# Seven-tap products of a fused token-mixing and expert kernel, shared anew between VectorE, GpSimd, TensorE and an adding transfer

## The diff under test

VectorE makes its last product (tap 4, `KV - 1`) for the upper half of the chunk's tokens only. GpSimd makes the lower half of that product (`part_product`), for which its weights hold three taps in place of two, and adds to it the lower half of VectorE's fourth product (tap 3); TensorE then transposes only the upper six blocks of tap 3, 66 blocks a chunk. GpSimd's two full products are no longer added on GpSimd, but by a transfer that it issues, which adds one onto the other in SBUF. In the last chunk GpSimd still makes the lower half of the product, but nothing is added, and all blocks are transposed. GpSimd's loop over the chunks is unrolled.

```diff
--- before.py
+++ after.py
@@ -36,6 +36,8 @@
 HALO = K - 1
 JD, JW, JM = J * D, J * H * K, J * M
 KV = 5
+PT = 4
+XP = PT * D // P
 KS = K + 1
 XB = JD // P
 E2 = 2
@@ -149,7 +151,7 @@
         r0 = (top[0] + 31) // 32 * 32
         x_raw, o = at("x_raw", r0, [P, 2, (J + HALO) * D])
         w_raw, o = at("w_raw", o, [P, 2, JW])
-        w_pool, o = at("w_pool", o, [P, 2, J * H, K - KV])
+        w_pool, o = at("w_pool", o, [P, 2, J * H, K - KV + 1])
         dT, o = at("dT", o, [P, 2, P])
         dx, o = at("dx", o, [P, JM])
         cT, o2 = at("cT", r0, [P, 2 * BQ, NT], F32R)
@@ -217,6 +219,7 @@
         w_max, w_sub, w_ex, w_sum, w_rec, w_norm = (sem(n) for n in ("w_max", "w_sub", "w_ex", "w_sum", "w_rec", "w_norm"))
         tap, last_tap = sem("tap"), sem("last_tap")
         pool_tap, pool_last, pool_add = sem("pool_tap"), sem("pool_last"), sem("pool_add")
+        part_tap, part_add = sem("part_tap"), sem("part_add")
         term = sem("term")
         eps_set, phi_set, one_set = sem("eps_set"), sem("phi_set"), sem("one_set")
         w_two, x_ps, xb_ps = sem("w_two"), sem("x_ps"), sem("xb_ps")
@@ -327,6 +330,7 @@
                 sp.dma_start(w_raw[:, par, :], w_d[:, bass.ds(c * JW, JW)]).then_inc(w_in[par], 16)
                 wait_for(sp, last_tap, c - 1)
                 wait_for(sp, pool_last, c - 1)
+                wait_for(sp, part_tap, c - 1)
                 if isinstance(c, int) and c == 0:
                     sp.dma_start(x_raw[:, 0, HALO * D:], x_d[:, 0:J * D]).then_inc(x_in[0], 16)
                     sp.wait_ge(halo_set, 1)
@@ -452,38 +456,48 @@
                 nc.gpsimd.tensor_tensor(v, v, rw[:, :].unsqueeze(2).broadcast_to([P, J * H, K]),
                                         ALU.subtract).then_inc(w_sub, 1)
 
+            def heads(v):
+                return v.rearrange("p (a g) -> p a g", g=G)
+
             def pool_product(c, par, k, dst):
                 if k == KV:
                     pool.wait_ge(x_in[par], 8 * (c - par) + 16)
-                    if isinstance(c, int) and c == 0:
+                    if c == 0:
                         pool.wait_ge(halo_in, 2 * nb * 16)
                     pool.wait_ge(w_two, c + 1)
                     wait_for(pool, x_ps, NB * (c - 1))
                 else:
-                    wait_for(pool, pool_add, c)
+                    wait_for(pool, pool_add, 16 * c)
                 t = K - 1 - k
-                xs = x_raw[:, par, t * D:t * D + JD].rearrange("p (a g) -> p a g", g=G)
+                xs = heads(x_raw[:, par, t * D:t * D + JD])
                 ws = w_pool[:, par, :, t:t + 1].broadcast_to([P, J * H, G])
-                nc.gpsimd.tensor_tensor(prod[:, dst, :].rearrange("p (a g) -> p a g", g=G), xs, ws, ALU.mult).then_inc(pool_tap if k == KV else pool_last, 1)
+                nc.gpsimd.tensor_tensor(heads(prod[:, dst, :]), xs, ws, ALU.mult).then_inc(pool_tap if k == KV else pool_last, 1)
+
+            def part_product(c, par):
+                t = K - KV
+                wait_for(pool, term, KV * c)
+                xs = heads(x_raw[:, par, t * D:(t + PT) * D])
+                ws = w_pool[:, par, 0:PT * H, t:t + 1].broadcast_to([P, PT * H, G])
+                nc.gpsimd.tensor_tensor(heads(prod[:, KV - 1, 0:PT * D]), xs, ws, ALU.mult).then_inc(part_tap, 1)
 
             def sums(c, par, last):
                 pool_product(c, par, KV, KV + par)
                 if not last:
                     w_shift(c + 1, 1 - par)
                 pool_product(c, par, KV + 1, KV + 2)
-                if last:
-                    return
-                pool.wait_ge(pool_tap, c + 1)
-                pool.wait_ge(pool_last, c + 1)
-                nc.gpsimd.tensor_tensor(prod[:, KV + par, :], prod[:, KV + par, :], prod[:, KV + 2, :], ALU.add).then_inc(pool_add, 1)
-
-            sums(0, 0, False)
-            sums(1, 1, False)
-            with pool.Fori(2, C - 3, 2) as c:
-                sums(c, 0, False)
-                sums(c + 1, 1, False)
-            sums(C - 2, 0, False)
-            sums(C - 1, 1, True)
+                if not last:
+                    pool.wait_ge(pool_tap, c + 1)
+                    pool.wait_ge(pool_last, c + 1)
+                    nc.gpsimd.dma_start(prod[:, KV + par, :], prod[:, KV + 2, :], accum_op=ALU.add).then_inc(pool_add, 16)
+                part_product(c, par)
+                if not last:
+                    pool.wait_ge(part_tap, c + 1)
+                    pool.wait_ge(tap, (KV - 1) * (c + 1))
+                    nc.gpsimd.tensor_tensor(prod[:, KV - 1, 0:PT * D], prod[:, KV - 1, 0:PT * D], prod[:, KV - 2, 0:PT * D],
+                                            ALU.add).then_inc(part_add, 1)
+
+            for c in range(C):
+                sums(c, c % 2, c == C - 1)
 
             def cut(q, n):
 
@@ -778,8 +792,8 @@
 
         @block.tensor
         def _(pe):
-            def add_term(c, src, first, last):
-                for n in range(XB):
+            def add_term(c, src, first, last, lo=0):
+                for n in range(lo, XB):
                     if first and n % 4 == 0:
                         wait_for(pe, xT_sb, NB * (c - 1) + n // 4 + 1)
                     mm = nc.tensor.matmul(p_conv[n // 4][:, n % 4 * P:(n % 4 + 1) * P], prod[:, src, n * P:(n + 1) * P],
@@ -795,10 +809,14 @@
                     pe.wait_ge(tap, (KV - 1) * c + k + 1)
                 else:
                     pe.wait_ge(last_tap, c + 1)
-                add_term(c, k, k == 0, k == KV - 1 and final(c))
+                    if final(c):
+                        pe.wait_ge(part_tap, c + 1)
+                    else:
+                        pe.wait_ge(part_add, c + 1)
+                add_term(c, k, k == 0, k == KV - 1 and final(c), XP if k == KV - 2 and not final(c) else 0)
 
             def pool_term(c, par):
-                pe.wait_ge(pool_add, c + 1)
+                pe.wait_ge(pool_add, 16 * (c + 1))
                 add_term(c, KV + par, False, True)
 
             def pool_products(c, par):
@@ -1145,12 +1163,12 @@
 
             def w_norms(c, par):
                 dve.wait_ge(w_rec, c + 1)
-                wait_for(dve, pool_last, c - 1)
+                wait_for(dve, part_tap, c - 1)
                 e = taps(w_exp[:, par, :], KS)
 
                 def first_taps():
-                    nc.vector.tensor_tensor(w_pool[:, par], e[:, :, 0:K - KV], p_wr.unsqueeze(2).broadcast_to([P, J * H, K - KV]),
-                                            ALU.mult).then_inc(w_two, 1)
+                    nc.vector.tensor_tensor(w_pool[:, par], e[:, :, 0:K - KV + 1],
+                                            p_wr.unsqueeze(2).broadcast_to([P, J * H, K - KV + 1]), ALU.mult).then_inc(w_two, 1)
 
                 start = isinstance(c, int) and c == 0
                 if not start:
@@ -1168,10 +1186,13 @@
                 elif k == 1 and isinstance(c, int) and c == 0:
                     dve.wait_ge(halo_in, 2 * nb * 16)
                 wait_for(dve, term, KV * (c - 1) + k + 1)
+                if k == KV - 2:
+                    wait_for(dve, part_add, c)
                 t = K - 1 - k
-                xs = x_raw[:, par, t * D:t * D + JD].rearrange("p (a g) -> p a g", g=G)
-                ws = p_w5[:, :, t - (K - KV):t - (K - KV) + 1].broadcast_to([P, J * H, G])
-                nc.vector.tensor_tensor(prod[:, k, :].rearrange("p (a g) -> p a g", g=G), xs, ws, ALU.mult).then_inc(tap if k < KV - 1 else last_tap, 1)
+                j = PT if k == KV - 1 else 0
+                xs = x_raw[:, par, (t + j) * D:t * D + JD].rearrange("p (a g) -> p a g", g=G)
+                ws = p_w5[:, j * H:, t - (K - KV):t - (K - KV) + 1].broadcast_to([P, (J - j) * H, G])
+                nc.vector.tensor_tensor(prod[:, k, j * D:].rearrange("p (a g) -> p a g", g=G), xs, ws, ALU.mult).then_inc(tap if k < KV - 1 else last_tap, 1)
 
             def chunk_max(c):
 
```

## The computation

```python
# x: (4, 3584, 192), weight_gen: (4, 3584, 8 heads, 7 taps), all float32
w = np.exp(weight_gen - np.max(weight_gen, axis=-1, keepdims=True))
w = w / (np.sum(w, axis=-1, keepdims=True) + 1e-09)
x_pad = np.concatenate([zeros(B, 6, D), x], axis=1)
x_unf = x_pad[:, idx, :].reshape(B, S, 7, 8, 24)       # idx[s, k] = s + k
out = np.einsum('bshk,bskhg->bshg', w, x_unf)          # the taps' products, summed
...                                                    # then _moe_ref and _moe2_ref
```

## The kernel as it stood

| what | before |
|---|---|
| median of 3 runs | 526.11 us |
| profiled execution, own time | 525.92 us |
| its span in the trace | 524.1 us |
| TensorE busy | 509.3 us (97%) |
| VectorE busy | 407.0 us (78%) |
| GpSimd busy | 222.2 us (42%) |
| ScalarE busy | 277.6 us (53%) |

### One profiled run, no edit

One profiled execution on the slowest core, in us unless ns is written; L12 is line 12 of the kernel. 1 busy time (PEld: TensorE's weight loads), 2 busy tenths in 40 slices (PEclk: granted clock), 3 DMA queues, 4 the chain that ended last, 5 costly groups with the idle time before them and its releaser, 6 DMA issues.

```text
span 524.1 us, 12531 instructions
## 1 busy us (share of the span) xinstructions
PE 509.3 (97%) x4064; PEld 472.5 (90%) x4064; DVE 407.0 (78%) x829; ACT 277.6 (53%) x612; POOL 222.2 (42%) x215
## 2 busy tenths in 40 slices
PE   6899999999999999999999999999999999999995
PEld 5799998899999658999999999999999999999995
DVE  6999999999998474877667777677776777767764
ACT  2244444444454353666556665556655566555662
POOL 5997888888874030522111521112511122111220
PEclk9999999999999999999999999999999999999999
DMA  8556667766320676140100341000330000100002
GB/s 266 182 186 184 199 223 227 222 207 203 123 106 2 215 227 183 37 136 39 53 30 30 89 117 55 30 30 31 110 121 30 30 31 32 60 30 30 31 30 68
DMA packets 36107, 55.49 MB, mean 106 GB/s; under 512 B 3180, under 2 KB 28972, under 8 KB 34408
## 3 DMA queue, kind: packets, MB, share of 16 engines
q1 hardware_dynamic: 35952, 54.76, 32.6%
q10 hardware_dynamic: 120, 0.28, 0.2%
HBM read 36.68 MB, written 11.01 MB: 91 GB/s over the span
## 4 chain that ended last, share of the span: by engine, by line
PE 89%; DVE 4%; ACT 2%; issue 1%; DMA 1%; POOL 0%; ACTq 0%; SPq 0%; DVEq 0%; POOLq 0%
PE bank L1036 33%; PE bank L785 20%; PE bank L1038 15%; PE bank L1008 11%; PE bank L816 3%; PE bank L827 3%; PE bank L853 2%; ACT xcT L597 1%; DMA w1e<-in_moe_w 1%; DVE prod L1174 1%; DVE logit L1252 1%; DVE rmx L1248 1%; PE bank L1050 1%; PE bank L841 1%; PE bank L843 1%
## 5 line engine op out<-in xcount | busy, mean ns | idle before, releaser
L1036 PE MATMUL bank<-w2s,h_hi 128*128 128x384 f32 x896 | 266.1, 353 | 0.0
L1038 PE MATMUL bank<-w2s,h_lo 128*128 128x192 f32 x896 | 224.2, 250 | 0.0
L1479 DVE SCALAR_TENSOR_TENSOR h_lo<-bank,h_hi 128x512 fp32r<-128x512 f32 x224 | 154.8, 691 | 73.5 <-ACT h_hi L738 60.7
L738 ACT ACTIVATE h_hi<-bank 128x512 fp32r<-128x512 f32 x224 | 135.0, 603 | 118.1 <-PE bank L1008 118.0
L1038 PEld LDWEIGHTS bank<-w2s,h_lo 128*128 128x128 f32 x896 | 170.4, 190 | 9.2
L1036 PEld LDWEIGHTS bank<-w2s,h_hi 128*128 128x128 f32 x896 | 168.9, 188 | 0.0
L528 POOL TENSOR_TENSOR y_all<-y_even 128x192 f32<-128x192 f32 x55 | 32.9, 598 | 228.4 <-ACT y_even L732 228.4
L785 PE MATMUL bank<-ident,prod 128*128 128x128 f32 x1020 | 119.5, 273 | 2.1 <-DVE prod L1174 2.1
L1174 DVE TENSOR_TENSOR prod<-x_raw,bank 128x1536 f32<-128x1536 f32 x70 | 119.8, 1744 | 0.1
L785 PEld LDWEIGHTS bank<-ident,prod 128*128 128x128 f32 x1020 | 111.9, 141 | 8.5 <-issue 4.5
L1008 PE MATMUL bank<-cT,gs 128*128 (+1 forms) x224 | 92.9, 415 | 0.1
(11 more groups left out here) (144 smaller groups left out, 382.1 us busy)
## 6 DMA issues: line engine op xcount, KB each, us to landing
x_raw<-in_x SPq DMA_DIRECT2D x13, 1344.0 KB, 6.1
out<-y_all SPq DMA_DIRECT2D x27, 384.0 KB, 2.4
sw<-in_moe_w SPq DMA_DIRECT2D x8, 768.0 KB, 8.7
cT<-eT_hi SPq DMA_DIRECT2D x32, 112.0 KB, 2.3
cT<-eT_lo SPq DMA_DIRECT2D x32, 112.0 KB, 2.3
w_raw<-in_weight_gen SPq DMA_DIRECT2D x14, 224.0 KB, 8.2
sw2b<-in_moe_w SPq DMA_DIRECT2D x1, 3072.0 KB, 15.9
sw2a<-in_moe_w SPq DMA_DIRECT2D x2, 768.0 KB, 8.3
```

What stands on the lines that cost most here:

```text
L738: nc.scalar.activation(h_hi[:, fc % 4, :], p_h[fc % 2][:, :], ACT.Relu).then_inc(hi_sb, 1)
L1036: nc.tensor.matmul(y_bank(par, s)[:, 0:2 * D], h_hi[:, fc % 4, s * P:(s + 1) * P], w2s[:, fc, :], start=(fc == 0), stop=False)
L1038: mm = nc.tensor.matmul(y_bank(par, s)[:, D:2 * D], h_lo[:, fc % 4, s * P:(s + 1) * P], w2s[:, fc, 0:D], start=False, stop=(fc == FC - 1))
L1479: nc.vector.scalar_tensor_tensor(h_lo[:, fc % 4, :], p_h[fc % 2][:, :], 0.0, h_hi[:, fc % 4, :].bitcast(F32), ALU.max, ALU.subtract).then_ ...
```

## On the chip

The edit cost 0.54% of the run time.

The kernel became slower: 528.28 us median of 12 runs (527.09 to 532.24) against 525.56 us of before (12 runs), a ratio of 1.0054 with a 95% interval of 1.0031 to 1.0078. The profiled execution has a span of 526.7 us, 2.6 us more than the 524.1 us of before.

A forecast was written before the change was run, and what follows sets the result against it. TensorE and VectorE were taken as full: 11.72 us a chunk falls to about 11.0, half the 0.7 us gain is lost to late transfers, likeliest 11.3. So 12 x 0.4 = 5 us gained, 521 us, range 514 to 531.

The forecast's parts named there:

- the 0.7 us that VectorE and TensorE were relieved of: First-stage chunks: half a product off VectorE and 6 of 72 transposes off TensorE gain at most 0.7 us a chunk.
- VectorE and TensorE would need about 11.0 us a chunk: First-stage chunks: after the relief, both full engines come to about 11.0 us a chunk.
- GpSimd's round for a chunk: GpSimd's work per first-stage chunk: 0.3 us less, plus issuing the transfer at a cost no row showed; put at 11.2 us.
- The base: First stage: the time before the change, taken from one chunk, 11.72 us (75.12 to 86.84).
- The adding transfer as the main risk: Transfer adding GpSimd's two products: 6.7 us estimated for 768 KB, with some 6 us until TensorE takes up the sum.
- Half of the gain: First-stage chunks: lateness of the adding transfer, spread over two chunks, loses about 0.35 us of the 0.7 us.
- The path that was named for a slower kernel: Adding transfer takes 9 us or more, TensorE waits each chunk, chunk about 12.3 us: 533 us; chance of slower 0.28.

## Afterwards

### Why the prediction was wrong

The forecast was 521 us, 5 us faster; it became 2.7 us slower (528.28 against 525.56 us, ratio 1.0054, 1.0031 to 1.0078).

The main cause is GpSimd, by the transfer that it issues. The change made GpSimd the full engine of the stage: issuing the adding transfer costs it about 1.5 us a chunk, and with that its work for a chunk comes to 11.4 to 11.5 us, against 11.61 us that a chunk took before. So of the 0.7 us that VectorE and TensorE were relieved of, 0.11 us a chunk arrived, 1.2 us over eleven chunks, and the beginning, where TensorE waited for GpSimd's new work, lost 3.75 us once. With the transfer issued by ScalarE, as a plain copy of the same bytes without the addition, the chunk fell to 11.03 us and the kernel to 520.96 us; with GpSimd still issuing it, but 16 KB in place of 768 KB (nearly all of the sum is left out), the chunk stayed at 11.41 us and the kernel at 527.10 us. The copy also landed sooner than the adding transfer, after 4.2 us instead of 6.0; whether a landing of 6.0 us would hold the chunk above 11.03 us once the issue is off GpSimd is not shown.

Point by point:

- **VectorE and TensorE would need about 11.0 us a chunk: right.** The half product takes 0.94 us, 0.07 us more than half of a whole one, and the weights of three taps 0.34 us, where 0.42 us were counted. With GpSimd's issue away the chunk is at 11.03 us.
- **GpSimd's round for a chunk, put at 11.2 us: too small, and the term that bound.** In the trace it is 11.51 us (79.96 to 91.47) with no wait for another engine between. The half product by itself is 1.53 us (estimated 1.41), the half addition 1.83 (1.74), and from the end of the second product (86.59) to the end of the half product (89.60) 3.01 us pass, 1.48 us more than that product needs. The Trainium skill ("DMA: Bandwidth & Descriptors", section on the anatomy of a DMA on the GpSimd path) lists the generation of descriptors as small and variable, among the parts of a transfer's fixed time. What an issue costs the engine was not small in this trace: 1.5 us of GpSimd for each transfer, and the same with 16 KB as with 768 KB.
- **The base was one long chunk.** The forecast measured the gain from 11.72 us, one chunk; the chunks of before alternate (11.72, then 11.49) and their mean is 11.61. A tenth of a microsecond in each chunk, 1.2 us in all, was counted that was never there.
- **The adding transfer as the main risk: sized well, priced wrongly.** Half of the gain was written off for a late landing. It lands after 6.0 us (median; 7.5 at most), estimated 6.7. With 16 KB and a landing of 2.1 us the kernel is only 1.2 us faster, not the 4 us that half of 0.7 us in each of twelve chunks comes to. The path that was named for a slower kernel, 12.3 us a chunk from a late transfer, is not what happened: the mean is 11.50 us.
- **The sum had no term for the first chunk.** By the marks of this trace, this turned a smaller gain into a loss. A term that TensorE needs from VectorE at 17.83 us now comes through GpSimd's order (issue, half product, half addition) at 20.68 us, and TensorE idled 4.13 us. Its clock was then granted at 0.50 from 20 to 24 us, and 24 transposes took 5.35 us instead of 2.84. The third chunk's weights came 3.75 us later, and as GpSimd has almost no idle time, only 0.11 us a chunk could be made up: 3.75 - 11 x 0.11 = 2.5 us, which is the 2.6 us by which the span grew. With the plain copy issued by ScalarE the third chunk's weights came 2.4 us sooner again (30.09 against 32.53 us).
- **Added up:** of the 5 us that were forecast, the longer chunk (11.50 in place of 11.3 us) takes 2.4 us over twelve chunks, the base (11.61 in place of 11.72) 1.3 us and the beginning 3.75 us. That leaves 2.45 us slower.

The lateness belongs to the beginning of the new way, not to the first chunk as such. With the first chunk computed in the old way, 13.61 us instead of 11.5 passed where the new way then began, and the kernel took 528.32 us, no faster. By its trace the last chunk's weights then came level with before (156.62 against 156.53 us), and 3 us were lost behind them: on loads that landed later, and about 1.2 us on TensorE's clock, granted at 0.50 from 210 to 212 us after a wait for one of those loads. That kernel had SyncE's loop over the loads unrolled; with the loop kept it took 528.15 us, and the loop unrolled in the kernel before cost nothing (525.11 us). Why the loads landed later is not explained, so a repaired beginning is not shown to make the kernel faster.

### What to carry to other kernels

When work goes from two full engines to a third, write down the third engine's whole round, with the time that it spends on issuing transfers, and compare it with the mean of many chunks, not with one: here 11.5 us stood against 11.61 us, and almost nothing could be won. An adding transfer does not free the engine that issues it: here it took about 1.5 us of GpSimd a chunk. ScalarE's copy at 520.96 us shows the price of the issue and leaves the addition out. By the Trainium skill ("DMA: Bandwidth & Descriptors", section on SWDGE, HWDGE and iDMA) only GpSimd can issue a transfer that adds; no run here tried another. And put a term for the beginning into the sum: a result that comes later by a detour is late once, in the first chunk that takes it, and where the detour's engine is full, as here, most of that lateness stays to the end of the stage (2.54 of 3.75 us).

### What the runs showed of the hardware that was not expected

The issue of a transfer by GpSimd cost about 1.5 us of that engine, the same for 16 KB and for 768 KB: 0.56 us of waiting for its own product, 0.88 us in the issue itself, and a following half product that reads 1.83 us where it is 1.53 us without an issue ahead of it. Part of the issue overlaps that product in the records.

A long wait of TensorE was followed by the lower of its two clock levels: after 4.13 us of idling the window from 20 to 24 us has a granted clock of 0.50 (1.2 of 2.4 GHz) and the next one 0.67, and in the kernel with the transfer alone in its first chunk 12 transposes took 2.82 instead of 1.53 us after a wait of 3.86 us. After the wait of 1.90 us, where the new way began one chunk later, 12 transposes took 1.50 us. The length of the wait alone does not tell, though: in the kernel with its first chunk in the old way the clock was 0.50 from 210 to 212 us after a wait of 1.13 us for a load, and with SyncE's loop kept it stayed at 1.00 after one of 1.17 us for the same load.

Queues that are full for 1.00 of the time cost little here: x landed after 6.9 us instead of 6.1 (medians of the page), and the kernel with 16 KB transfers, its queues at 0.65 to 0.74 in the windows from 47 to 135 us, was 1.2 us faster with x landing after 5.8 us. The runs of the kernels with the full adding transfer lie further apart, though: 527.09 to 532.24 us, against 526.3 to 528.1 us with 16 KB.
